# Sharing the PSUM copies between ScalarE and VectorE in every block, and splitting the next x one step later

## What was changed

Three things. (1) Of the four copies of banks 4 to 7 at the end of every block, ScalarE keeps chunks 0 and 1 and VectorE makes chunks 2 and 3; before, that was so for the very last block alone. In the first MLP both engines make them in step 0 of the next block, VectorE behind its g_lo. (2) The stores, and PE's wait for a bank, count on both semaphores. (3) ScalarE writes x_hi of the next block at the beginning of step 14 (SLOTS - 2), ahead of ln_exp; before, in the middle of step 13, between g_his and start_h. VectorE's part, x_los, stays at the beginning of its step 14.

```diff
@@ sync engine
             def store_x2(i):
-                sp.wait_ge(y_act, i * KC + KC)
+                sp.wait_ge(y_act, i * 2 + 2)
+                sp.wait_ge(y_dve, i * 2 + 2)
@@ scalar engine
-            def copy_y(n, chunks=range(KC)):
+            def copy_y(n):
 
                 act.wait_ge(y_stored, n * 16 + 16)
-                for c in chunks:
+                for c in range(2):
                     act.wait_ge(y_done, n * KC + c + 1)
                     nc.scalar.activation(y_sb[:, c, :], bank[4 + c][:, :], ACT.Copy).then_inc(y_act, 1)
 
             def step(i, m, last=False, y_before=None):
+                if m == SLOTS - 2:
+                    x_his(i + 1, (h_ready, (i + 1) * SLOTS))
                 if not (last and m == SLOTS - 1):
                     ln_exp(*slot_after(i, m, 1))
                 g_his(i, m)
-                if m == SLOTS - 3:
-                    x_his(i + 1, (h_ready, (i + 1) * SLOTS))
                 if not (last and m >= SLOTS - 2):
                     start_h(*slot_after(i, m, 2))
                 if y_before is not None:
                     copy_y(y_before)
@@ vector engine
-            def last_y():
-                n = 2 * NBLK - 1
+            def copy_y(n):
+
                 dve.wait_ge(y_stored, n * 16 + 16)
                 for c in range(2, 4):
                     dve.wait_ge(y_done, n * KC + c + 1)
@@
-            def step(i, m, last=False):
+            def step(i, m, last=False, y_before=None):
                 if m == SLOTS - 2:
                     x_los(i + 1)
...
                 make_g_lo(i, m)
+                if y_before is not None:
+                    copy_y(y_before)
@@
                 for m in range(2, SLOTS):
                     step(i, m)
-                step(i + 1, 0)
+                step(i + 1, 0, y_before=i)
                 step(i + 1, 1)
@@ second MLP
+            copy_y(NBLK - 1)
             make_c(0, 0)
             step_b(0, 0)
             with dve.Fori(0, NBLK - 1) as i:
                 for j in range(1, JS):
                     step_b(i, j)
+                copy_y(i + NBLK)
                 step_b(i + 1, 0)
...
-            last_y()
+            copy_y(2 * NBLK - 1)
@@ tensor engine
             def bank_left(n, c):
 
-                pe.wait_ge(y_act, (n - 1) * KC + c + 1)
+                pe.wait_ge(y_act if c < 2 else y_dve, (n - 1) * 2 + c % 2 + 1)
```

More of the change, by code:

```diff
@@ L922, in store_x2 @@
             def store_x2(i):
-                sp.wait_ge(y_act, i * KC + KC)
+                sp.wait_ge(y_act, i * 2 + 2)
+                sp.wait_ge(y_dve, i * 2 + 2)
                 sp.dma_start(x2T[:, :, bass.ds(i * BLK, BLK)], y_sb[:, :, :]).then_inc(y_stored, 16)
             def store_out(i):
-                sp.wait_ge(y_act, (NBLK + i) * KC + KC)
+                sp.wait_ge(y_act, (NBLK + i) * 2 + 2)
+                sp.wait_ge(y_dve, (NBLK + i) * 2 + 2)
                 sp.dma_start(out_v[i, :, :, :], y_sb[:, :, :]).then_inc(y_stored, 16)
@@ L969, in _ @@
             for c in (0, 2, 1, 3):
[L970 to L973, removed]
+                sp.wait_ge(y_act if c < 2 else y_dve, (2 * NBLK - 1) * 2 + c % 2 + 1)
                 sp.dma_start(out_v[NBLK - 1, :, c, :], y_sb[:, c, :]).then_inc(y_stored, 16)
@@ L1107, in _ @@
                 step_b(NBLK - 1, j, last=True)
-            copy_y(2 * NBLK - 1, range(2))
+            copy_y(2 * NBLK - 1)
         @block.vector
```

## What the kernel has to compute

```python
# attention in chunks of 32 with 16 + 8 context keys and 8 memory keys, then
x = attn_out.transpose(0, 2, 1, 3).reshape(3072, 512)
h = x @ w_in                                   # 512 -> 2048
P = a[0] + a[1]*h + a[2]*h**2 + a[3]*h**3
Q = 1.0 + abs(b[0])*abs(h) + abs(b[1])*h**2
x2 = (P / (Q + 1e-6)) @ w_out                  # 2048 -> 512
out = (((x2 @ w1) * (x2 @ w2)) @ w3) @ w_out2  # 512 -> 1024 -> 512
```

## The kernel as it stood

| | kernel before |
|---|---|
| median of three runs | 1165.78 us |
| the profiled execution | 1163.84 us, span 1162.1 us |
| PE busy | 1130.8 us, 97% |
| VectorE (DVE) busy | 758.3 us, 65% |
| ScalarE (ACT) busy | 634.7 us, 55% |
| GpSimd (POOL) busy | 195.2 us, 17% |
| chain that ended last | PE 49%, DVE 24%, issue 4%, ACT 2% |
| granted TensorE clock | full |

### Profiler output for the unedited kernel

How to read it: one execution, slowest core, us unless ns; L and a number is a source line. 1 busy time by engine, 2 the same in 40 slices (tenths; PEclk the granted TensorE clock), 3 DMA queues, 4 the chain that set the end, 5 groups by cost and what they waited for, 6 DMA issues and landing times.

```text
span 1162.1 us, 16875 instructions
## 1 busy us (share of the span) xinstructions
PE 1130.8 (97%) x5776; PEld 929.7 (80%) x5776; DVE 758.3 (65%) x1223; ACT 634.7 (55%) x1303; POOL 195.2 (17%) x224
## 2 busy tenths in 40 slices
PE   8988999889999999999999999999999999999998
PEld 6876777678878888888888888888888888888886
DVE  4389999969999999999999898841112121111111
ACT  3267888867687687687787787731212222121211
POOL 3525555502212212212210010010000000000000
PEclk9999999999999999999999999999999999999999
DMA  7867888521121121121120025520101002010000
GB/s 262 250 160 191 203 202 209 154 64 55 46 82 54 45 81 54 45 81 54 45 72 0 0 72 217 181 110 1 73 0 36 36 0 72 0 72 0 36 1 37
DMA packets 138161, 97.43 MB, mean 84 GB/s; under 512 B 88976, under 2 KB 117648, under 8 KB 137104
## 3 DMA queue, kind: packets, MB, share of 16 engines
q1 hardware_dynamic: 138128, 97.02, 27.3%
HBM read 65.54 MB, written 31.46 MB: 83 GB/s over the span
## 4 chain that ended last, share of the span: by engine, by line
PE 49%; DVE 24%; issue 4%; ACT 2%; ACTq 0%; DVEq 0%
PE banks L1244 22%; PE banks L1259 11%; PE banks L1228 8%; PE banks L163 8%; DVE nr L1149 5%; DVE nr L1146 4%; DVE nr L1153 4%; DVE g_lo L1158 3%; DVE sq L1129 3%; DVE poly L1136 3%; DVE poly L1139 1%; DVE x_lo L1115 1%; ACT y_sb L1051 1%; ACT habs L1025 0%; ACT sq L1028 0%
## 5 line engine op out<-in xcount | busy, mean ns | idle before, releaser
L1228 PE MATMUL banks<-g_hi,weights 128*128 128x512 f32 x768 | 252.1, 390 | 3.3 <-DVE g_lo L1158 2.9
L163 PE MATMUL banks<-x_hi,weights 128*128 128x512 f32 x768 | 251.7, 390 | 1.9 <-PEq L173 1.9
L1244 PE MATMUL banks<-x_hi,weights 128*128 128x512 f32 x768 | 244.2, 389 | 0.0
L1187 DVE TENSOR_TENSOR nr<-habs,banks 128x512 f32<-128x512 f32 x48 | 33.0, 688 | 256.7 <-ACT habs L1081 256.7
L1228 PEld LDWEIGHTS banks<-g_hi,weights 128*128 128x128 f32 x768 | 144.1, 188 | 35.5 <-DVE g_lo L1158 5.4
L163 PEld LDWEIGHTS banks<-x_hi,weights 128*128 128x128 f32 x768 | 144.6, 188 | 32.3 <-issue 2.4
L1244 PEld LDWEIGHTS banks<-x_hi,weights 128*128 128x128 f32 x768 | 144.1, 188 | 30.0
L1081 ACT ACTIVATE habs<-banks 128x512 f32<-128x512 f32 x48 | 28.6, 596 | 245.2 <-PE banks L1244 245.2
L163 PE MATMUL banks<-x_lo,weights 128*128 128x512 f32 x384 | 149.6, 390 | 0.0
L1228 PE MATMUL banks<-g_lo,weights 128*128 128x512 f32 x384 | 149.5, 389 | 0.0
L1244 PE MATMUL banks<-x_lo,weights 128*128 128x512 f32 x384 | 149.4, 389 | 0.0
(11 more groups left out here) (87 smaller groups left out, 1803.2 us busy)
## 6 DMA issues: line engine op xcount, KB each, us to landing
x_raw<-x_transposed_dram SPq DMA_DIRECT2D x12, 1024.0 KB, 5.3
weights<-second_mlp_weights_dram SPq DMA_DIRECT2D x8, 1536.0 KB, 6.3
second_mlp_weights_dram<-split SPq DMA_DIRECT2D x16, 512.0 KB, 3.0
qk_sb<-in_q SPq DMA_DIRECT2D x24, 256.0 KB, 3.4
qk_sb<-in_k SPq DMA_DIRECT2D x24, 256.0 KB
v_sb<-in_v SPq DMA_DIRECT2D x24, 256.0 KB, 2.9
x_transposed_dram<-y_sb SPq DMA_DIRECT2D x24, 256.0 KB, 3.1
x_transposed_dram<-y_sb SPq DMA_DIRECT2D x6, 1024.0 KB, 4.9
```

The source lines that it names most:

```text
L163: last = nc.tensor.matmul(bank[m % 4][:, :], slot[:, m, a, cols], x[:, c, :], start=c == 0 and n == 0, stop=c == KC - 1 and n == 2)
L1228: last = nc.tensor.matmul(bank[4 + c][:, :], slot[:, m, a, cols], g[:, m % G_BUFS, :], start=m == 0 and n == 0, stop=m == SLOTS - 1 and n ...
L1244: last = nc.tensor.matmul(bank[2 * (j % 2) + w][:, :], bslot[:, j, 2 + 2 * w + a, cols], x[:, c, :], start=c == 0 and n == 0, stop=c == KC ...
```

## Measured

Slower: a run takes 0.52% more time than it did.

The changed kernel took 1170.27 us (median of 6 runs, 1168.33 to 1173.03), the kernel before 1164.49 us (6 runs, 1163.3 to 1165.82): ratio 1.0052, 95% interval 1.0041 to 1.0063. It became slower by 5.8 us. The profiled execution took 1171.1 us, with a span of 1169.3 us, 7.2 us more than before.

The account below looks back on a forecast made before the run. The prediction took VectorE to bound the first MLP up to 601 us and PE the second MLP. Copies +2.7 us and later split +4.0 us sum to +6.7 us, less slack: 1172 us, range 1167 to 1175.5.

Parts of the forecast that it names:

- VectorE sets the pace up to 601 us: First MLP, blocks from 340 to 601 us: VectorE paces PE, so whatever is added to VectorE's stream adds time.
- Less about 0.45 us of slack: First MLP blocks up to 601 us: time added to VectorE's stream counts only after about 0.45 us of slack.
- The copies, +2.7 us: Block ends: VectorE's two copies add 1.3 us, its 0.4 us wait goes; net 0.9 us in three blocks, +2.7 us.
- The later split, 1.0 us in four blocks: Head of step 14: VectorE idles over 1 us for x_hi, collision moves back; 1.0 us in four blocks, +4.0 us.
- From 601 us on VectorE has some 5 us to spare per block: From 601 us on: GpSimd's weight pieces are over, so VectorE has some 5 us to spare per block.
- The other side, 1165 us: Step 14: later start separates VectorE's x_lo from GpSimd's, saving more than new idle time; 1165 us; faster 0.06, same 0.12.

## Afterwards

### Why the prediction was right, and where its terms were off

The main cause of the measured 5.8 us is that the change makes VectorE's stream longer in the blocks of the first MLP in which VectorE, not PE, sets the pace. Per block it grew from 87.49 to 89.02 us, 1.53 us more, of which the later split of x makes 1.03 (measured alone: 88.52 us apart) and the copies 0.53 (measured alone: 88.02). Alone, the later split costs 4.9 us and the shared copies 1.5 us; together they make 6.4, against 5.8 measured for both at once, a difference within the intervals.

**VectorE sets the pace up to 601 us: right.** The prediction read this from 87.49 us between blocks where 384 matmuls at 0.2266 us need 87.0, from VectorE waiting only 0.4 us in a block, and from PE's weight loads waiting for g_lo. With GpSimd's weight pieces cut to 32 of 512 columns, VectorE had time to spare, the blocks ran at 87.05 us, and the same change cost 1.0 us instead of 5.8. The pieces slow VectorE: beside one, two of its operations took 1.53 and 1.67 us, and beside the small ones 0.73 and 0.69. That makes 7.3 us in each block that has four pieces.

**"Less about 0.45 us of slack": wrong as a step.** The 0.45 us between 87.04 and 87.49 isn't slack; VectorE had already used it up. Each part added its full length to the period, and the two lengths added up. The prediction hardly used this step.

**The copies, +2.7 us: mechanism right, size too large.** Measured alone they cost 1.5 us, and 0.53 us per block. VectorE's two copies take 1.19 us. The credit for ScalarE's shorter copies was set at the one listed wait of 0.4 us, and was 0.67: the two steps around ScalarE's four copies took 4.97 and 5.22 us against 4.76 for a free one, part of it in a gap too short to be listed. A kernel in which VectorE made two more copies that nobody reads, with ScalarE's four left as they were, lost the same 1.5 us. So it isn't the handover of banks to another engine that costs, and ScalarE's relief is worth nothing: its delay of VectorE disappears as soon as VectorE comes later.

**The later split, 1.0 us in four blocks: right; one place was missed.** With x_hi written later alone the period grew by 1.03 us, and the first block, which the prediction counted as probable, grew as much (from PE's first matmul on g to the copies 87.05 us before and 88.08 with the whole change). The prediction saw idle time of over 1 us for x_hi, and the collision with GpSimd's two x_lo moving back as it was. In the trace VectorE idles 0.97 and 0.35 us, its own two x_lo take 0.69 and 1.37 us where they took 3.48, and are over at the same distance from g_lo as before. Then sq runs beside GpSimd's second x_lo and takes 1.78 us where it took 0.74. So there was more idle time than predicted (1.3 us), and a collision that was not only moved but also about 0.4 us smaller (1.7 us for 2.1); the two differences nearly cancelled. That GpSimd's work slows VectorE's is shown for the weight pieces, which were cut; that the slow x_lo and sq are slow for the same reason is read from the timeline, where each overlaps an operation of GpSimd that began earlier. No run took GpSimd's x_lo away, so what the idle time and the moved collision cost one by one stays open. The Trainium skill, in "SBUF — State Buffer", section "Who interferes with whom", says that a VectorE instruction with two SBUF inputs contends with a GpSimd instruction that reads SBUF, and that the one that comes second blocks. The trace agrees: with both inputs in SBUF, x_lo took 1.78 us (3.48 for both) begun behind GpSimd's and 0.69 us begun ahead of it, and sq took 1.78 us beside GpSimd and 0.74 us without it.

**"From 601 us on VectorE has some 5 us to spare per block", so that nothing is lost there: right for one block, wrong for the end of the next.** The spare time is even larger, by an estimate 6.8 us (the 7.3 us that the pieces cost, less the 0.45 by which VectorE's block was longer than PE's), and in the last block but one PE lost only 0.1 us. But at the end of the last block of the first MLP nothing is left for PE to run ahead with: in the last step it has only the product with that step's g_lo, so VectorE's delay at step 14 can't be made up. With x_hi written later alone, PE waited 0.5 us for g_lo there, and the last two blocks together grew by 0.96 us, of which 0.9 fell in the last two steps. The sum of the trace is then 4 x 1.03 us for the split in the first four blocks, 0.96 for the last two and 3 x 0.53 for the copies, 6.7 us against 6.6 in the profiled executions. The copies' overestimate (1.2 us) and the missed end (1.0 us) nearly cancelled: that the total came out so close is partly luck.

**The other side, 1165 us, did not come.** It was that the later start would separate VectorE's x_lo from GpSimd's and save more than the new idle time costs. VectorE's x_lo did get faster, by 1.4 us (3.48 to 2.06), since GpSimd starts later relative to it; but the idle time of 1.3 us took that back, and sq, the next operation, became 1.0 us slower.

### What to carry to other kernels

An engine that is busy 65% of a kernel can still set the pace of a stage: compare the period of one block with what each engine needs for it, and ask which engine has no waits there. Work moved onto such an engine costs its length, less only the waits that it removes, and these are best read from the distance between two equal instructions (here g_lo to g_lo), since short waits are not listed (here 0.37 us was listed, and 0.67 lost). Moving a producer later on an engine with time to spare is not free when its consumer is the engine without any, and the last iteration of a loop, where nothing is left to run ahead with, needs a look of its own.

### What the runs showed of the hardware that was not expected

In this kernel the collision between VectorE and GpSimd did not disappear when VectorE was idle for part of it; most of it moved to the next VectorE instruction with two SBUF inputs: sq took 1.78 us instead of 0.74. The order of starting mattered: an x_lo of VectorE begun 0.57 us ahead of GpSimd's took 0.69 us, and in the kernel before, where both began behind GpSimd's, 1.78 us each. GpSimd's four weight pieces per block, 11.8 us of its work, cost VectorE 7.3 us, and so turned the stage from PE's (87.05 us per block) into VectorE's (87.49).
